# Two MLP layers in tiles of 512 tokens instead of 384, with linear attention in 128-token chunks of all head pairs

### What is the reference?

```python
for t in range(S):                                   # S = 768
    state = alpha[t][:, None] * state + outer(k[t], v[t])      # per batch and head, 48 x 48
    y[t] = q[t] @ state
x = y.transpose(0, 2, 1, 3).reshape(B * S, H * D)    # 3072 x 384
h = x @ w1_in                                        # 3072 x 2048
g = where(h >= 1, h, where(h <= -1, 0, (h + 1) ** 2 / 4))
x = g @ w1_out
h = x @ w2_in
out = (h * cos(h)) @ w2_out
```

### What was edited?

The kernel is rewritten around tiles of 512 tokens: six tiles that run across the batch borders, 96 steps for a layer, one loop of 192 steps for both layers. The output part of layer 2 now takes its stationary operand from the weights, as layer 1 does, and writes the transposed output. GpSimd no longer takes part in the steady steps: ScalarE makes the high part and VectorE the low part. The attention works on chunks of 128 tokens of all four head pairs, 24 chunks; each chunk is split into two halves of 64 tokens, and every attention matmul is at most 64 by 64 on the array. The scans over 127 or 128 elements of before become two 512-element scans for a chunk whose segments are restarted by a pattern. The attention output comes out transposed, is split in high and low parts, and goes through DRAM to the MLP's input tile. Four chunks run ahead of layer 1; chunks 4 to 7 start every three steps, the others every four.

```diff
-TT = 384
-TILES = S // TT
+TT = 512
+TILES = B * S // TT
+STEPS = TILES * FT
+SUB = 64
+CHUNK = 2 * SUB
+CHUNKS = B * S // CHUNK
+FIRST = TT // CHUNK
+QI = SUB + D
+K_COLS = PAIRS * CHUNK
+O_BANK, H_BANK, X_BANK, Z_BANK, H2_BANK = 0, 3, 4, 6, 4
+STARTS = {g: 3 * (g - FIRST) if g < 2 * FIRST else 4 * (g - 2 * FIRST) + 3 * FIRST for g in range(FIRST, CHUNKS)}
+SLOT_A = {s: g for g, s in STARTS.items()}
+SLOT_B = {s + 2: g for g, s in STARTS.items()}
+SLOT_C = {**{STARTS[g + 1]: g for g in range(FIRST, CHUNKS - 1)}, STARTS[CHUNKS - 1] + 4: CHUNKS - 1}
...
+        def pe_hidden(pe, j, slot, bank):
+                for i, (a, c) in enumerate(((0, 0), (0, 1), (1, 0))):
+                    mm = pe.matmul(ps[:, bank, :], w_hl[:, j, a, k * P:(k + 1) * P], x_hl[:, slot, c, k, :],
+                                   start=k == 0 and i == 0, stop=k == KT - 1 and i == 2)
+            return mm
...
+        def pe_h(pe, s, m):
+            if m < STEPS:
+                t, j = divmod(m, FT)
+                if j == 0:
+                    pe.wait_ge(s[f"xin{t % 2}"], 64 * (t // 2 + 1))
+                if t == 0:
+                    name, count = lo_done(j)
+                    pe.wait_ge(s[name], count)
+                if m >= 1:
+                    pe.wait_ge(s["hc"], m)
+                pe_hidden(pe, j, t % 2, H_BANK).then_inc(s["h"], 1)
+                i = m - STEPS
+                t, j = divmod(i, FT)
+                if j == 0:
+                    pe.wait_ge(s[f"x2in{t % 2}"], 16 * (t // 2 + 1))
+                if t == 0:
+                    pe.wait_ge(s["wlo2"], j + 1)
+                if i >= 4:
+                    pe.wait_ge(s["gm"], m - 3)
+                pe_hidden(pe, j, t % 2, H2_BANK + i % 4).then_inc(s["h2"], 1)
...
+        def pe_o(pe, s, m):
+            t, j = divmod(m, FT)
+            pe.wait_ge(s["gl"], m + 1)
+            for k in range(KT):
+                if j == 0 and 1 <= t <= TILES:
+                    pe.wait_ge(s["olo"], KT * (t - 1) + k + 1)
+                elif j == 0 and t > TILES:
+                    pe.wait_ge(s["oev"], KT * (t - TILES - 1) + k + 1)
+                for i, (a, c) in enumerate(((0, 0), (0, 1), (1, 0))):
+                    mm = pe.matmul(ps[:, O_BANK + k, :], w_hl[:, j, a, DM + k * P:DM + (k + 1) * P],
+                                   g_hl[:, m % 3, c, :], start=j == 0 and i == 0, stop=j == FT - 1 and i == 2)
+                if j == FT - 1 and k < KT - 1:
+                    mm.then_inc(s["ob"], 1)
+            mm.then_inc(s["o"], 1)
...
+        def pe_mlp(pe, s, slots=None, flag=None):
+            pe_h(pe, s, 0)
+            pe_h(pe, s, 1)
+            for n in range(2 * STEPS):
+                if n + 2 < 2 * STEPS:
+                    pe_h(pe, s, n + 2)
+                if slots is not None:
+                    slots(pe, n)
+                pe_o(pe, s, n)
+                if flag is not None and n == STEPS + FT:
+                    flag(pe)
...
+        def pe_slots(pe, n):
+            if n in SLOT_C:
+                pe_qs(pe, SLOT_C[n])
+            if n in SLOT_A:
+                pe_scores(pe, SLOT_A[n])
+            if n in SLOT_B:
+                pe_kv(pe, SLOT_B[n])
+                pe_av(pe, SLOT_B[n])
+            if n == STEPS - 3:
+                pe.wait_ge(sem["ylo"], 2 * CHUNKS)
+                pe.wait_ge(sem["s0"], CHUNKS)
+            pe.wait_ge(sem["warm"], 1)
+                pe.matmul(ps[:, H_BANK, 0:P], h_sb[:, 0, 0:P], h_sb[:, 0, 0:P], start=True, stop=True)
+            for g in range(FIRST):
+                pe_scores(pe, g)
+                pe_kv(pe, g)
+                pe_av(pe, g)
+                pe_qs(pe, g)
+            pe_mlp(pe, sem, pe_slots, pe_flag)
+                pe_scan(pe)
+                pe_mlp(pe, rep)
...
+        def act_mlp(act, s, urgent=None, later=None):
+            for m in range(STEPS):
+                act_copy_relu(act, s, m)
+                if evacuated(m) is not None:
+                    act_evac1(act, s, evacuated(m))
+                if urgent is not None:
+                    urgent(act, m)
+                act_g_hi(act, s, m)
+                if m + EARLY_W < FT:
+                    act_w_hi(act, s, m + EARLY_W)
+                if m >= STEPS - FT + 3:
+                    act_w_hi(act, s, FT + m - (STEPS - FT + 3))
+                if later is not None:
+                    later(act, m)
+            for J in range(2 * FT - 3, 2 * FT):
+                act_w_hi(act, s, J)
+            for m in range(STEPS, 2 * STEPS):
+                act_turn(act, s, m)
+                if m > STEPS:
+                    act_g_hi(act, s, m - 1)
+                if evacuated(m) == TILES - 1:
+                    act_evac1(act, s, TILES - 1)
+                act_sin(act, s, m)
+                if evacuated(m) is not None and evacuated(m) >= TILES:
+                    act_evac2(act, s, evacuated(m) - TILES)
+            act_g_hi(act, s, 2 * STEPS - 1)
+            act_evac2(act, s, TILES - 1)
...
+        def dve_mlp(dve, s, urgent=None, later=None, judge=None, flag=None):
+            for m in range(STEPS):
+                dve_gate(dve, s, m)
+                if evacuated(m) is not None:
+                    dve_evac1(dve, s, evacuated(m))
+                if urgent is not None:
+                    urgent(dve, m)
+                dve_g_lo(dve, s, m)
+                if m + EARLY_W < FT and (m + EARLY_W) % 2 == 1:
+                    w_lo(dve, s, m + EARLY_W)
+                if m >= STEPS - FT + 3:
+                    w_lo(dve, s, FT + m - (STEPS - FT + 3))
+                if later is not None:
+                    later(dve, m)
+            for J in range(2 * FT - 3, 2 * FT):
+                w_lo(dve, s, J)
+            if judge is not None:
+                judge(dve)
+            for m in range(STEPS, 2 * STEPS):
+                dve_frac(dve, s, m)
+                if m > STEPS:
+                    dve_g_lo(dve, s, m - 1)
+                if evacuated(m) == TILES - 1:
+                    dve_evac1(dve, s, TILES - 1)
+                dve_g2(dve, s, m)
+                if flag is not None and m == STEPS + 2 * FT:
+                    flag(dve)
+            dve_g_lo(dve, s, 2 * STEPS - 1)
...
+        def pool_mlp(pool, s):
+            for J in range(EARLY_W + EARLY_W % 2, FT, 2):
+                w_lo(pool, s, J)
...
+        def act_urgent(act, m):
+            if m - 2 in SLOT_A:
+                act_kt(act, SLOT_A[m - 2])
+            if m - 2 in SLOT_C:
+                act_y(act, SLOT_C[m - 2])
...
+        def act_later(act, m):
+            if m - 1 in SLOT_A:
+                act_guard(act, SLOT_A[m - 1], 0)
+            if m - 2 in SLOT_A:
+                act_guard(act, SLOT_A[m - 2], 1)
+            for g in range(FIRST):
+                act_guard(act, g, 0)
+                act_kt(act, g)
+                act_guard(act, g, 1)
+                act_y(act, g)
+                act_w_hi(act, sem, g)
+            act_w_hi(act, sem, FIRST)
+            act_mlp(act, sem, act_urgent, act_later)
+                act_scan(act)
+                for J in range(EARLY_W):
+                    act_w_hi(act, rep, J)
+                act_mlp(act, rep)
...
+        def dve_urgent(dve, m):
+            if m - 2 in SLOT_A:
+                dve_mask(dve, SLOT_A[m - 2])
+            if m - 2 in SLOT_C:
+                dve_y(dve, SLOT_C[m - 2])
+            if m - 2 in SLOT_B:
+                dve_states(dve, SLOT_B[m - 2])
+                dve_next_decay(dve, SLOT_B[m - 2] + 1)
...
+        def dve_later(dve, m):
+            if m - 1 in SLOT_A:
+                dve_prep_p(dve, SLOT_A[m - 1])
+            if m + 1 in SLOT_A:
+                dve_prep_x(dve, SLOT_A[m + 1])
+            dve.wait_ge(sem["const"], 48)
+            dve_prep_x(dve, 0)
+            dve_prep_p(dve, 0)
+            for g in range(FIRST):
+                dve_mask(dve, g)
+                dve_prep_x(dve, g + 1)
+                dve_states(dve, g)
+                dve_next_decay(dve, g + 1)
+                if g + 1 < FIRST:
+                    dve_prep_p(dve, g + 1)
+                dve_y(dve, g)
+                if g % 2 == 1:
+                    w_lo(dve, sem, g)
+            dve_mlp(dve, sem, dve_urgent, dve_later, dve_judge, dve_flag)
+                dve.memset(sel, 0.0).then_inc(rep["a_sel"], 1)
+                dve.wait_ge(rep["a_sel"], 1)
+                dve.memset(sel[HALF_P:, 1:2], 1.0)
+                dve_scan(dve)
+                for J in range(1, EARLY_W, 2):
+                    w_lo(dve, rep, J)
+                dve_mlp(dve, rep)
...
+        def act_copy_relu(act, s, m):
+            act.wait_ge(s["h"], m + 1)
+            if m >= 2:
+                act.wait_ge(s["gm"], m - 1)
+            act.activation(h_sb[:, m % 2, :], ps[:, H_BANK, :], ACT.Copy).then_inc(s["hc"], 1)
+            act.wait_ge(s["hc"], m + 1)
```

(240 more changed lines are left out.)

1260 lines of the change are left out of this document (326 added, 934 removed).

### Where does the old version spend its time?

One profiled execution on the slowest core, in us unless ns is written; L12 is line 12 of the kernel. 1 busy time (PEld: TensorE's weight loads), 2 busy tenths in 40 slices (PEclk: granted clock), 3 DMA queues, 4 the chain that ended last, 5 costly groups with the idle time before them and its releaser, 6 DMA issues.

```text
span 1036.0 us, 18030 instructions
## 1 busy us (share of the span) xinstructions
PE 993.7 (96%) x5892; PEld 938.5 (91%) x5892; DVE 812.9 (78%) x1691; ACT 417.4 (40%) x893; POOL 376.2 (36%) x346
## 2 busy tenths in 40 slices
PE   7989899999999999999999998999999999999997
PEld 6878789989889899889899998999999999999996
DVE  7688987887887778878865997777777777777775
ACT  3444444443444444335343553333333333333332
POOL 3344443343442433433422433333333333333332
PEclk7599999999999999999999999999999999999999
DMA  5414211111211211111201342011010101010000
GB/s 169 134 47 128 83 46 53 53 49 50 76 63 40 73 53 52 46 53 52 77 1 46 124 129 99 30 41 46 23 46 23 46 23 46 23 46 23 12 13 27
DMA packets 24337, 58.56 MB, mean 57 GB/s; under 512 B 1984, under 2 KB 15552, under 8 KB 23232
## 3 DMA queue, kind: packets, MB, share of 16 engines
q1 hardware_dynamic: 24256, 57.55, 17.2%
HBM read 43.38 MB, written 14.16 MB: 56 GB/s over the span
## 4 chain that ended last, share of the span: by engine, by line
DVE 27%; PE 12%; ACT 7%; issue 5%; POOL 0%; ACTq 0%; DVEq 0%; POOLq 0%
DVE work L582 15%; PE ps L193 11%; DVE work L595 7%; ACT work L589 6%; DVE work L577 4%; DVE g_hl L600 1%; PE ps L413 0%; PE ps L460 0%; POOL g_hl L264 0%; ACTq L588 0%; DVE g_hl L261 0%; PE ps L457 0%; ACT o_sb L280 0%; PE ps L419 0%; PE ps L452 0%
## 5 line engine op out<-in xcount | busy, mean ns | idle before, releaser
L264 POOL TENSOR_TENSOR g_hl<-work,g_hl 128x384 fp32r<-128x384 f32 x256 | 266.4, 1041 | 573.7 <-DVE g_hl L261 304.0
L193 PE MATMUL ps<-x_hl,w_hl 128*128 128x384 f32 x2304 | 455.8, 342 | 2.4 <-issue 2.4
L193 PEld LDWEIGHTS ps<-x_hl,w_hl 128*128 128x128 f32 x2304 | 403.3, 190 | 4.2 <-issue 4.0
L193 PE MATMUL ps<-g_hl,w_hl 128*128 128x384 f32 x1152 | 230.9, 344 | 1.7 <-POOL g_hl L264 1.7
L193 PE MATMUL ps<-w_hl,g_hl 128*128 128x384 f32 x1152 | 226.2, 340 | 5.3 <-POOL g_hl L264 5.3
L193 PEld LDWEIGHTS ps<-w_hl,g_hl 128*128 128x128 f32 x1152 | 199.4, 189 | 12.9 <-POOL g_hl L264 6.3
L193 PEld LDWEIGHTS ps<-g_hl,w_hl 128*128 128x128 f32 x1152 | 200.9, 192 | 3.9 <-POOL g_hl L264 2.0
L589 ACT ACTIVATE work<-work 128x384 f32<-128x384 f32 x128 | 67.2, 525 | 259.5 <-DVE work L582 259.5
L582 DVE TENSOR_TENSOR work<-h_sb,work 128x384 f32<-128x384 f32 x128 | 158.4, 1237 | 4.9
L595 DVE TENSOR_TENSOR work<-ps,work 128x384 f32<-128x384 f32 x128 | 71.4, 557 | 82.0 <-ACT work L589 81.8
L257 DVE TENSOR_TENSOR work<-work 128x384 f32<-128x384 f32 x128 | 77.8, 608 | 41.3 <-ACT work L238 38.0
(11 more groups left out here) (60 smaller groups left out, 854.6 us busy)
## 6 DMA issues: line engine op xcount, KB each, us to landing
qka_sb<-qka SPq DMA_DIRECT2D x32, 504.0 KB, 4.0
w_raw<-w SPq DMA_DIRECT2D x30, 384.0 KB, 3.1
x_dram<-o_hl SPq DMA_DIRECT2D x8, 1152.0 KB, 4.2
x_hl<-x_dram SPq DMA_DIRECT2D x8, 1152.0 KB, 5.9
v_sb<-v SPq DMA_DIRECT2D x32, 144.0 KB, 4.2
out<-o_sb SPq DMA_DIRECT2D x7, 576.0 KB, 3.0
work<-w SPq DMA_DIRECT2D x2, 384.0 KB, 8.7
out<-o_sb SPq DMA_DIRECT2D x3, 192.0 KB, 3.0
```

The source lines that it names most:

```text
L193: m = e.matmul(dst, stat(a), mov(c), start=first and i == 0, stop=last and i == 2)
L264: e.tensor_tensor(g_hl[:, n % 4, 1, :], g_sb[:, n % 2, :], g_hl[:, n % 4, 0, :].bitcast(F32), ALU.subtract)\
```

### What were the times without the change?

| | before |
|---|---|
| median of 3 runs | 1038.69 us (1036.5 to 1039.73) |
| profiled execution, its time | 1037.82 us |
| profiled execution, its span | 1036.0 us |
| mean granted TensorE clock | 0.974 |
| TensorE matmul busy | 993.7 us (96%), 5892 records |
| VectorE busy | 812.9 us (78%), 1691 instructions |
| ScalarE busy | 417.4 us (40%), 893 |
| GpSimd busy | 376.2 us (36%), 346 |
| DMA moved | 58.56 MB |

### Faster or slower?

| | before | after |
|---|---|---|
| median time | 1037.74 us (1036.5 to 1039.73, 4 runs) | 1061.86 us (1060.53 to 1064.66, 4 runs) |
| span of the profiled execution | 1036.0 us | 1059.3 us |
| mean granted TensorE clock | 0.974 | 0.919 |
| TensorE matmul busy | 993.7 us | 909.2 us |
| start of the first hidden matmul of layer 1 | 47.29 us | 64.09 us |

A forecast was written before the change was run, and what follows sets the result against it. The prediction took TensorE to bound both layers and summed 70 us for the head, 548 us for layer 1 and 400 us for layer 2 with its tail to 1018 us, range 970 to 1075.

The forecast's parts named there:

- the 25 us put down for waits in layer 1: Layer 1: 25 us of TensorE waits, 3 us at each of five tile borders and 10 us where VectorE's scans delay the activation.
- the head (70): The part ahead of layer 1: taken as 70 us, after about 75 us left of the span before.
- layer 1 (548): Layer 1: 393 us of steps plus 20 chunks of 6.5 us make 523 us; with 25 us of waits, 548 us.
- layer 2 with its tail (400: Layer 2 with its tail: 400 us; its 96 steps make 393 us against 401 us before, still bound by TensorE.
- A matmul of 512 columns takes 227 ns, a step 4.09 us.: TensorE in both layers: 213 + 14 = 227 ns a matmul, 4.09 us a step, 393 us for 96 steps.
- 64 small matmuls, 128 records of 50 ns, 6.5 us a chunk.: Attention on TensorE in layer 1: half-width weights halve about 100 ns a record to 50 ns, 6.5 us for each chunk.
- The danger named as the strongest: Attention in layer 1: small matmuls stay at 75 ns a record, 20 chunks cost 64 us more, the time is 1082 us.
- Waits for the scans.: Layer 1: VectorE's scans, some 2.5 us for 512 elements, delay the activation and cost 10 us.

### Why was the prediction wrong?

The forecast was a kernel 2% faster, 1018 us in a range of 970 to 1075; it came out 2.3% slower, 1061.86 us. The step that failed is the 25 us put down for waits in layer 1: TensorE stood idle there for 97.5 us, and the lower clock that came with it had no term in the sum.

The main cause of the outcome is that TensorE stands idle in layer 1 for inputs that come late by the order of the work. In the profiled execution it waited 44.7 us for decayed queries in chunks 4 to 23 and 47.0 us for the input tile at five tile borders, and its granted clock in the stretch from 64 to 560 us was 0.90 where the kernel before had 0.99. Moving one VectorE scan and product a step earlier took the kernel from 1061.86 to 1013.37 us; moving the attention of tiles 2 to 5 four steps earlier took it to 1012.86 us; both together to 969.76 us, which is 6.5% faster than the kernel before. No work was left out in any of the three. Of the 91.5 us by which both moves shortened layer 1 in the profiled executions, 63.6 us are idle time of TensorE and 27.9 us are the same matmuls done faster, with a granted clock of 0.98 in that stretch.

By stretches of the two profiled executions: the first hidden matmul starts 16.8 us later; from there to the first hidden matmul of layer 2, at 614.83 us before and 647.42 us after, the kernel after takes 583.3 us against 567.5, 15.8 us more; the rest takes 411.9 us against 421.2, 9.3 us less. Together +23.3 us, the difference of the spans. Against the forecast the kernel after took 64.1 us for the head (70), 583.3 us for layer 1 (548) and 411.9 us for layer 2 with its tail (400; some 4 us of this are the last matmuls of layer 1, which run behind the first ones of layer 2).

Point by point:

- *A matmul of 512 columns takes 227 ns, a step 4.09 us.* Right: nine matmuls take 2.04 us, so a step 4.08 us. Layer 2 is bound by TensorE, as said.
- *64 small matmuls, 128 records of 50 ns, 6.5 us a chunk.* Also wrong, in the other direction. The 50 ns were scaled from the 100 ns that records with 128-column weights took, as if records ran one after another. The kernel after issues them round the four 64x64 parts of the array, and a chunk took about 2.35 us at full clock; with the same matmuls ordered part by part it took 5.65 us, near the estimate, and the kernel with both moves went from 969.76 to 1016.06 us. In the kernel after, all small matmuls of layer 1 took 55 us of TensorE's time, where 130 us had been put down: 75 us in favour of the change. The danger named as the strongest (75 ns a record, 1082 us) did not come.
- *25 us of waits: five borders at 3 us each, and 10 us where scans delay the activation.* The step that failed and turned the sign: 97.5 us. The forecast for a border was a way of two transfers of 4.2 us with some 8 us of other work beside it; that leaves 0.4 us, and the 3 us were not worked out from it. A border cost 6.6 to 10.7 us. At the one shown below the way took 12.2 us and TensorE had less than 2 us of work left when it began. With the load taking an older half tile ahead of the stores, the waits at the borders fell from 47.0 to 24.3 us; with the attention of tiles 2 to 5 moved four steps ahead, those of four borders went. The timelines of the kernel after, at one of the borders, in the order of what happens:

VectorE's row, then ScalarE's. VectorE makes the last low parts of the attention output, done at 273.07 us, while ScalarE runs its range check until 274.43 us:

```profile
272.31 0.76 DVE L360 TENSOR_TENSOR y_hl<-ps,y_hl 112x256 fp32r<-112x256 f32 x2 [0.39 <-ACT y_hl L355]
```

```profile
274.22 0.21 ACT L243 ACTIVATION_READ_ACCUMULATOR junk<-in_sb 112x1 f32 x1
```

The DMA queue, which handles its entries in order, waits for that check before a load of keys, and only then issues the eight stores, 4.14 us for the eight, and after their landing the two loads:

```profile
274.50 0.31 SPq L145 DMA_DIRECT2D in_sb<-chunks  x1
274.87 4.14 SPq L174 DMA_DIRECT2D x_dram<-y_hl  x8
280.82 0.94 SPq L183 DMA_DIRECT2D x_hl<-x_dram  x2
```

and TensorE starts again at 285.32 us, 12.2 us after the output was there, its first nine matmuls then at half the pace:

```profile
272.62 2.20 PE L413 MATMUL ps<-g_hl,w_hl 128*128 128x512 f32 x9
285.32 4.21 PE L378 MATMUL ps<-x_hl,w_hl 128*128 128x512 f32 x9 [10.50 <-DMA x_hl<-x_dram]
```

- *Waits for the scans.* The scans were cheaper than estimated, 1.22 us for 512 elements and not 2.5, so it was not the load of VectorE. Still TensorE waited 44.7 us, and not for the activation but for the decayed queries. What was missed is their place: the query decay of a chunk came after the low part of the step, 0.9 to 6.6 us behind the point where TensorE's order has the score matmuls, in each of 20 chunks. With that scan and product moved a step earlier these waits went from all 20 chunks. The prediction compared engine loads and did not follow one chunk through both orders.
- *The clock.* Left out of the sum. Between the first hidden matmul of layer 1 and that of layer 2 lie 190 groups of nine matmuls. They took 430.6 us of TensorE's time without the idle time, and 387.7 us would have been 227 ns each: 43 us more. It was 29 us with the decay moved alone and 23 us with both moves. A part of this is not the clock but the change between large and small matmuls (2.13 us for a group ahead of small ones and 2.18 us behind them, instead of 2.04), which the kernel before has too (38 us more in all, counted in the same way, at a clock of 0.99). Of the 43 us, 20 went with the waits.
- *The head.* Forecast 70 us, 5 us less than what was left of the span before, a remainder that mixes the head with other parts; by the start of the first hidden matmul it is 64.1 us against 47.3, 16.8 us longer. TensorE there waits 4.24 and 4.91 us for states that hang on late chunk loads, and 12.34 us for the first tile through DRAM:

```profile
37.57 1.11 PE L317 MATMUL ps<-in_sb,u_sb 48*48 48x64 f32 x32 [4.24 <-issue]
...
50.65 1.11 PE L317 MATMUL ps<-in_sb,u_sb 48*48 48x64 f32 x32 [4.91 <-issue]
```

```profile
64.09 4.21 PE L378 MATMUL ps<-x_hl,w_hl 128*128 128x512 f32 x9 [12.34 <-DMA x_hl<-x_dram]
```

before, it went from the transposed attention output, in on-chip memory, right into the hidden matmuls:

```profile
47.29 7.68 PE L193 MATMUL ps<-x_hl,w_hl 128*128 128x384 f32 x27 [1.22 <-issue]
```

Reordering the loads of the head brought the start 4.7 us forward; that the rest of the 16.8 us is the way through DRAM is read from the trace, not tried.

So layer 1 was forecast as 393 + 130 + 25 us and took 431 + 55 + 97 us (groups of nine, small matmuls, idle time). The errors in the small matmuls and the idle time, 75 and 72 us, almost cancelled; what is left is the 38 us by which the groups of nine took longer than forecast. That the time came out only 4% above the forecast, and inside its range, is luck.

### What carries over to other kernels?

When work is laid between the steps of a pipeline, follow one item through the order of every engine, from the write that makes an input to the place where the consumer stands in its own order. Busy shares of 59% (VectorE) and 46% (ScalarE) said nothing of 92 us of waits here, and two changes of order were worth 9% of the time. A queue that handles entries in order is one of these engines: a transfer waits for what every entry ahead of it waits for. Small matmuls did better alternating between parts of the array: 969.76 us against 1016.06 us for the same work part by part.

### What did the runs show of the hardware?

- Matmuls of at most 64 by 64 on four parts of the array, issued round the parts, start 28 ns apart (weights of 48 by 64, 112 columns, plain float32 records) and 66 ns apart when one part is used eight times in a row.
- The clock did not follow the small matmuls. From 64 to 560 us it was 0.90 with both kinds of waits, 0.94 with either gone, 0.98 with both gone, with the same matmuls, and 0.97 when, with both waits gone, the small ones took more than twice as long. After 10.5 us idle the first nine matmuls took 4.14 us at a granted clock of 0.50 (1.2 GHz); after 2.50 us idle it was 0.71 over the next 4.2 us, and after 1.48 us idle 1.00 (2.4 GHz). The Trainium skill's page "TensorE: Matmul & The Clock Gate", section "What's actually happening", says that "the default state is throttled, and activity releases the throttle"; these runs agree.
- A rounded float32 matmul takes its columns at 2.4 GHz and 13 to 14 ns more, at 384 columns (174 ns) and at 512 (227 ns).
- A VectorE scan of 512 elements took 1218 ns, where one of 127 took 633 ns and one of 128 in the other direction 485 ns: one long scan with restarts costs half to 0.63 of four short ones.
- Issuing eight transfers of 96 KB took 4.14 us of the queue, 0.52 us each.
